# Moving the softmax division from the probabilities to the attention output, and filling decay rows by DMA

## The diff under test

1. The exponentials go to the transposes undivided. The row sums of all 8 heads are gathered as columns of `rsum`; with the last head's transposes they are transposed too, DVE adds epsilon and takes the reciprocal, and they are stored to `rden_dram`. For each block, two DMAs broadcast them over 64 partitions each into `r_den`, and DVE multiplies `x_raw` by it before the split.
2. The decay is no longer made by GpSimd from a row and a column. `ncum` is written to DRAM once per query tile, less the value at the tile's first row (a shift of the whole row, which the softmax cancels), and each tile's rows in `prob` are filled by a broadcasting DMA. GpSimd only adds the mask on the diagonal block.

```diff
+    "load_ncum": ([-1.58], [-1.6]),     # was [-2.05], [-1.6]
-    "decay": ([-1.45, -1.35, -1.25], [-1.0, -0.95]),
+    "mask": ([-1.3], [-1.0]),
-    "norm": ([-0.2], [0.05]),
+    "den_rows": ([0.64], [0.34]),       # after the last head only
+    "store_den": ([0.75], [0.45]),
-X_HIGH, X_LOW = (5.8, 0.7), (2.6, 0.0)
+R_LOAD = 4.2
+X_NORM, X_HIGH, X_LOW = (3.0, 0.75), (2.7, 0.7), (2.2, 0.0)
             def load_ncum(b, j):
-                ge(sp, s_decay, tiles(b, j - 1))
-                sp.dma_start(ncum_row[:, j % 2, 0:kw], ncum_dram[bass.ds(row(b, j), 1), 0:kw].to_broadcast([P, kw]))
-                sp.dma_start(cum_col[:, j % 2, :], ccol_dram[:, bass.ds(row(b, j), 1), :].rearrange("p a t -> p (a t)"))
+                ge(sp, s_tr, 2 * (number(b, j) - 1))
+                for i in PASS_TILES[pass_of(j)]:
+                    m, k = ROWS[i], KEYS[i]
+                    sp.dma_start(prob[0:m, j % 2, OFF[i]:OFF[i] + k],
+                                 ncum_dram[bass.ds(row(b, j), 1), i, 0:k].to_broadcast([m, k]))
+            def store_den(b, j):
+                sp.wait_ge(s_den, halves(b, j) + 1)
+                for h in range(H):
+                    sp.dma_start(rden_dram[bass.ds(b + (j >= H), 1), h // 2, h % 2, i0:i0 + nt, :].rearrange("a t s -> (a t) s"),
+                                 den_row[nt * h:nt * h + nt, :])
+            def load_r(b, t):
+                sp.wait_ge(s_den_st, 16 * H * T)
+                ge(sp, s_xnorm[-1], T - 1)
+                for two in range(2):
+                    src = rows[bass.ds(b + t // 2, 1), :, two, s0:s0 + BLK].to_broadcast([D, KC, BLK])
+                    sp.dma_start(r_den[D * two:D * two + D, :, :], src)
             def turn(b, j, g):
-                    pe.wait_ge(s_norm, n + 1)
+                    pe.wait_ge(s_exp, tiles(b, j) + len(PASS_TILES[pass_of(j)]))
+                if g == 0 and j % H == H - 1:
+                    last = nc.tensor.transpose(ps_t[:, g, DEN_AT:DEN_AT + P], rsum[:, pass_of(j), :], ident[:, :])
-                if kind == "norm":
-                    nc.vector.tensor_scalar(rden[...], rsum[...], EPS, None, ALU.add)
-                    nc.vector.reciprocal(rden[...], rden[...])
-                    for i in PASS_TILES[p]:
-                        last = nc.vector.tensor_scalar(t, t, rden[0:ROWS[i], buf, i:i + 1], None, ALU.mult)
+                if kind == "den_rows":
+                    nc.vector.tensor_scalar(t, ps_t[0:DEN[p], 0, DEN_AT:DEN_AT + P], EPS, None, ALU.add)
+                    nc.vector.reciprocal(t, t)
+            def x_norm(T, part):
+                nc.vector.tensor_tensor(x_raw[:, k0:k1, :], x_raw[:, k0:k1, :], r_den[:, k0:k1, :], ALU.mult)
-                if kind == "decay":
-                    nc.gpsimd.tensor_tensor(t, ncum_row[0:m, buf, 0:KEYS[i]], cum_col[0:m, buf, i:i + 1].to_broadcast([m, KEYS[i]]), ALU.add)
-                    nc.gpsimd.tensor_tensor(t, t, causal[0:m, 0:m], ALU.add)
+                if kind == "mask":
+                    for i in PASS_TILES[p]:
+                        nc.gpsimd.tensor_tensor(t, t, causal[0:m, 0:m], ALU.add)
             # once, at the start
-            nc.vector.tensor_scalar(ncum[:, 0:S], f_sb[:, :], -1.0 / SCALE, None, ALU.mult)
+            for i in range(QT):
+                last = nc.vector.tensor_scalar(ncum[:, i, :], f_sb[:, :], f_sb[:, P * i:P * i + 1], -1.0 / SCALE,
+                                               ALU.subtract, ALU.mult)
```

More of the change, by code:

```diff
@@ L69 @@
 ]
+DEN = [len(tiles_of) * H for tiles_of in PASS_TILES]
+DEN_MAX = max(DEN)
+DEN_AT = 3 * P
 GCOLS = [[sum(ROWS[i] for _, _, members in group for i in members) for group in groups] for groups in GROUPS]
@@ L164, in pass_steps @@
     p = pass_of(j)
-    return [(time + at * slot, (kind, j, PASS_TILES[p][i] if kind in ("decay", "score", "reduce", "exp") else i))
-            for kind, times in WHEN.items() for i, at in enumerate(times[p]) if kinds is None or kind in kinds]
+    return [(time + at * slot, (kind, j, PASS_TILES[p][i] if kind in ("score", "reduce", "exp") else i))
+            for kind, times in WHEN.items() for i, at in enumerate(times[p])
+            if (kinds is None or kind in kinds) and (kind not in ONCE or j % H == H - 1)]
 def in_order(steps):
@@ L228, in turn_steps @@
         for part in range(len(X_PARTS)):
-            steps += [(end - X_LOAD[part], ("load_x", blk + 1, part)), (end - X_HIGH[part], ("x_high", blk + 1, part)),
+            steps += [(end - X_LOAD[part], ("load_x", blk + 1, part)), (end - X_NORM[part], ("x_norm", blk + 1, part)),
+                      (end - X_HIGH[part], ("x_high", blk + 1, part)),
                       (end - X_LOW[part], ("x_low", blk + 1, part))]
+        steps.append((end - R_LOAD, ("load_r", blk + 1, 0)))
     if blocks == 2:
@@ L256, in attention_feed_forward @@
         w_lo = sb("w_lo", [P, FC, 2 * DM], F32R)
+        with ExitStack() as early:
+            f_sb = sb("f_sb", [NH, S], scope=early)
+            logf = sb("logf", [NH, S], scope=early)
+            zero_row = sb("zero_row", [NH, S], scope=early)
+            ncum = sb("ncum", [NH, QT, S], scope=early)
         x_raw = sb("x_raw", [P, KC, BLK])
+        r_den = sb("r_den", [P, KC, BLK])
         x_hi = sb("x_hi", [P, KC, BLK], F32R)
@@ L288, in attention_feed_forward @@
         nmax = sb("nmax", [P, 2, QT])
[L289 to L296, removed]
+        rsum = sb("rsum", [P, 2, P])
+        den_row = sb("den_row", [DEN_MAX, P])
         pt_hi = sb("pt_hi", [P, 2, max(map(max, GCOLS))], F32R)
@@ L315, in attention_feed_forward @@
         s_vhi, s_vlo = sem("v_hi_ready"), sem("v_lo_ready")
-        s_dec0, s_decay = sem("decay_filled"), sem("decay_masked")
+        s_decay = sem("decay_masked")
         s_score, s_ttr, s_exp = sem("score_ready"), sem("score_reduced"), sem("exp_ready")
-        s_den, s_rden, s_norm = sem("den_ready"), sem("rden_ready"), sem("prob_ready")
+        s_den0, s_den, s_den_st = sem("den_copied"), sem("den_ready"), sem("den_stored")
+        s_r_in, s_xnorm = sem("r_den_in"), [sem(f"x_norm_ready{part}") for part in range(len(X_PARTS))]
         s_tr, s_pthi, s_ptlo = sem("turned"), sem("pt_hi_ready"), sem("pt_lo_ready")
@@ L352, in into, with fills @@
             return per_load // 2 * NPASS * b + per_load // 2 * (H + j - j % 2) + per_load
+        def fills(b, j):
+            per_half = [len(tiles_of) * 16 * H // 2 for tiles_of in PASS_TILES]
+            before = 0 if j >= H else -per_half[1]
+            return sum(per_half) * b + (sum(per_half) + before + 16 * len(PASS_TILES[pass_of(j)]) * (j % H // 2 + 1))
         def w_low_wait(eng, c):
@@ L404, in store_x @@
                 sp.dma_start(dst, x_head[:, j % 2, q0 - first:q1 - first]).then_inc(s_xst[h], 16)
+            def store_den(b, j):
+                sp.wait_ge(s_den, halves(b, j) + 1)
+                tiles_of = PASS_TILES[pass_of(j)]
+                nt, i0 = len(tiles_of), tiles_of[0]
+                for h in range(H):
+                    sp.dma_start(rden_dram[bass.ds(b + (j >= H), 1), h // 2, h % 2, i0:i0 + nt, :].rearrange("a t s -> (a t) s"),
+                                 den_row[nt * h:nt * h + nt, :]).then_inc(s_den_st, 16)
+            def load_r(b, t):
+                T = 2 * b + (1 + t)
+                sp.wait_ge(s_den_st, 16 * H * T)
+                ge(sp, s_xnorm[-1], T - 1)
+                s0 = BLK * (t % 2)
+                rows = rden_dram.rearrange("b k two t s -> b k two (t s)")
+                for two in range(2):
+                    src = rows[bass.ds(b + t // 2, 1), :, two, s0:s0 + BLK].to_broadcast([D, KC, BLK])
+                    sp.dma_start(r_den[D * two:D * two + D, :, :], src).then_inc(s_r_in, 16)
             def x_raw_free(T, part):
@@ L465, in step @@
                     load_x1(b, j, i)
+                if kind == "store_den":
+                    store_den(b, j)
+                if kind == "load_r":
+                    load_r(b, j)
                 if kind == "store_y":
@@ L474, in _ @@
                     step(what, -1)
+            load_r(-1, 2)
             with sp.Fori(0, B - 1) as b:
@@ L590, in _ @@
             pe.wait_ge(s_ident, 1)
[L591 to L594, removed]
             for what in first_batch_steps():
@@ L700, in _ @@
                     w_high(what[1])
-                elif what[0] == "x_high":
-                    x_high(1, what[2])
                 elif what[0] in WHEN:
                     attention_step(what, -1)
-            x_high(1, 1)
+            for part in range(len(X_PARTS)):
+                x_high(1, part, normed=True)
             def turn_of_loop(b, blocks):
@@ L757, in attention_step @@
                                                    accum_out=nmax[0:m, buf, i:i + 1]).then_inc(s_ttr, 1)
-                if kind == "norm":
[L759 to L764, removed]
-                    for i in PASS_TILES[p]:
-                        t = prob[0:ROWS[i], buf, OFF[i]:OFF[i] + KEYS[i]]
```

(27 more changed lines are left out.)

62 lines of the change are left out of this document (26 added, 36 removed).

## The program it belongs to

```python
cum = np.cumsum(np.log(np.clip(f, 0.0001, 1.0)), axis=-1)
scores = np.matmul(q, k.transpose(0, 1, 3, 2)) / np.sqrt(D)
scores = np.where(causal, -1e9, scores + cum[:, :, :, None] - cum[:, :, None, :])
attn = np.exp(scores - np.max(scores, axis=-1, keepdims=True))
attn = attn / (np.sum(attn, axis=-1, keepdims=True) + 1e-09)
x = np.matmul(attn, v).transpose(0, 2, 1, 3).reshape(B * S, H * D)
h = x @ w_in                                   # layer 1
x = (np.maximum(h, 0) + alpha * np.minimum(h, 0)) @ w_out
h = x @ w_in2                                  # layer 2
g = np.where(h >= 1, h, np.where(h <= -1, 0, (h + 1) ** 2 / 4))
out = g @ w_out2
```

## The kernel as it stood

| | |
|---|---|
| runs | 1197.32, 1194.43, 1196.76 us (median 1196.76) |
| span of the profiled execution | 1190.4 us |
| PE busy | 1088.7 us (91%) |
| DVE busy | 797.9 us (67%) |
| GpSimd busy | 622.2 us (52%) |
| ScalarE busy | 491.1 us (41%) |
| DMA queue, share of 16 engines | 26.2% |

### Profiler output for the unedited kernel

How to read it: one execution, slowest core, us unless ns; L and a number is a source line. 1 busy time by engine, 2 the same in 40 slices (tenths; PEclk the granted TensorE clock), 3 DMA queues, 4 the chain that set the end, 5 groups by cost and what they waited for, 6 DMA issues and landing times.

```text
span 1190.4 us, 23857 instructions
## 1 busy us (share of the span) xinstructions
PE 1088.7 (91%) x7525; PEld 1031.6 (87%) x7525; DVE 797.9 (67%) x1820; ACT 491.1 (41%) x1156; POOL 622.2 (52%) x757
## 2 busy tenths in 40 slices
PE   3559999998999998999998999989999999999998
PEld 2448888986888997888997789989999999999998
DVE  5987787957687967887968863575555445555444
ACT  5663445533444543454534431443333222333222
POOL 5767558747557747668747542763233332323322
PEclk9757999998889999999998989999999999999999
DMA  7662324332324332324332305320010101101000
GB/s 212 186 179 66 93 75 121 86 93 77 92 62 114 101 87 88 93 75 126 93 101 79 85 27 189 111 71 24 17 40 0 40 0 40 40 0 40 0 20 20
DMA packets 57072, 91.12 MB, mean 77 GB/s; under 512 B 15952, under 2 KB 37456, under 8 KB 56976
## 3 DMA queue, kind: packets, MB, share of 16 engines
q1 hardware_dynamic: 56976, 89.94, 26.2%
HBM read 75.60 MB, written 14.16 MB: 75 GB/s over the span
## 4 chain that ended last, share of the span: by engine, by line
PE 54%; issue 16%; POOL 14%; DVE 12%; DMA 2%; ACT 1%; POOLq 0%; DVEq 0%; SPq 0%; ACTq 0%
PE ps_u L561 25%; PE ps_u L575 24%; POOL prob L896 5%; DVE prob L767 4%; PE ps_t L526 4%; POOL prob L900 3%; POOL g_lo L914 2%; POOL k_lo L882 2%; DVE pt_lo L772 1%; DVE g_tmp L783 1%; POOL v_st L887 1%; DVE prob L756 1%; POOL x_lo L905 1%; DVE q_st L742 1%; DMA cum_col<-ccol_scratch 1%
## 5 line engine op out<-in xcount | busy, mean ns | idle before, releaser
L914 POOL TENSOR_TENSOR g_lo<-g_tmp,g_hi 128x288 fp32r<-128x288 f32 x256 | 210.9, 828 | 406.2 <-ACT g_hi L663 406.1
L561 PE MATMUL ps_u<-x_hi,w_hi 128*128 128x288 f32 x1024 | 314.8, 307 | 14.0 <-POOL w_lo L925 7.6
L575 PE MATMUL ps_u<-g_hi,w_hi 128*128 128x288 f32 x1024 | 311.9, 305 | 1.8 <-POOL g_lo L914 1.7
L561 PE MATMUL ps_u<-x_lo,w_hi 128*128 128x288 f32 x1024 | 309.7, 302 | 0.0
L561 PE MATMUL ps_u<-x_hi,w_lo 128*128 128x288 f32 x1024 | 308.8, 302 | 0.0
L575 PE MATMUL ps_u<-g_hi,w_lo 128*128 128x288 f32 x1024 | 306.8, 300 | 0.0
L575 PE MATMUL ps_u<-g_lo,w_hi 128*128 128x288 f32 x1024 | 303.4, 296 | 0.0
L561 PEld LDWEIGHTS ps_u<-x_hi,w_hi 128*128 128x128 f32 x1024 | 199.4, 195 | 19.2 <-issue 11.3
L575 PEld LDWEIGHTS ps_u<-g_hi,w_hi 128*128 128x128 f32 x1024 | 196.5, 192 | 4.3 <-POOL g_lo L914 1.9
L561 PEld LDWEIGHTS ps_u<-x_lo,w_hi 128*128 128x128 f32 x1024 | 199.8, 195 | 0.3
L561 PEld LDWEIGHTS ps_u<-x_hi,w_lo 128*128 128x128 f32 x1024 | 199.8, 195 | 0.0
(11 more groups left out here) (58 smaller groups left out, 1620.0 us busy)
## 6 DMA issues: line engine op xcount, KB each, us to landing
qk_raw<-qk SPq DMA_DIRECT2D x128, 192.0 KB, 3.3
w_stage<-w SPq DMA_DIRECT2D x32, 512.0 KB, 4.7
ncum_row<-ncum_scratch SPq DMA_DIRECT2D x32, 288.0 KB, 3.3
ncum_row<-ncum_scratch SPq DMA_DIRECT2D x32, 192.0 KB, 3.0
v_raw<-v SPq DMA_DIRECT2D x32, 160.0 KB, 3.4
y_scratch<-y_sum SPq DMA_DIRECT2D x8, 576.0 KB, 3.3
y<-y_sum SPq DMA_DIRECT2D x8, 576.0 KB, 3.1
x_raw<-x_scratch SPq DMA_DIRECT2D x8, 432.0 KB, 3.5
```

The costliest lines, as they stand in the source:

```text
L561: last = nc.tensor.matmul(ps_u[:, u % 2, 0:BLK], w[:, fc, P * k:P * k + P], x[:, k, :], start=(k == 0 and x is x_hi and w is w_hi), stop=( ...
L575: last = nc.tensor.matmul(ps_u[:, u % 2, 0:BLK], w[:, fc, DM + P * m:DM + P * m + P], x[:, c, :], start=(c == 0 and w is w_hi and x is g_h ...
L914: nc.gpsimd.tensor_tensor(g_lo[:, fc % HALF, :], g_tmp[:, fc % RING, :], g_hi[:, fc % HALF, :].bitcast(F32), ALU.subtract).then_inc(s_glo, 1)
```

## A guess before measuring

It took DVE to bound the first batch and TensorE to be nearly always busy from 170 us on. From 1196.8 us it took 12, added 2 and 3, then took 12 and 4: 1174 us, range 1154 to 1190.

## On the chip

The edit cost 1.9% of the run time.

The changed kernel takes 1214.16 us (median of 4 runs, 1210.73 to 1216.47) against 1195.6 us of the kernel before on the same chip: a ratio of 1.0192, 95% interval 1.0149 to 1.0235. It is slower by 1.9%; the profiled execution's span is 1212.8 us against 1190.4 us.

What follows compares the result with a forecast made beforehand.

Steps and rivals of the forecast that it cites:

- the head (up to the first feed-forward product) 7 us shorter: Before the loop: 12 us gained from less DVE work, less 2 us at the start and 3 us for the sums.
- the loop 16 us shorter: In the layer-1 loop: 12 us gained from the probabilities' shorter wait, plus 4 us between 88 and 170 us.
- The first batch is bound by DVE: From 25 to 85 us DVE sets the pace; about 20 us less DVE work was booked as 12 us gained.
- The start costs 2 us: Before 25 us, fills of several rows and five subtractions replace a row, a column and one multiply: 2 us lost.
- the sums 3 us at the end of the first batch: There x waits for the sums' trip by DMA and a multiply before its split: 3 us lost.
- The fills' and boundaries' losses in the loop: Late fills and x's multiply near block boundaries halve the gain from TensorE's 24.5 us wait, leaving 12 us.
- The loop's start, up to 170 us: Between 88 and 170 us the change was booked to gain 4 us.
- The strongest other side: Fills miss the mask's turn in most of 56 loop passes, holding DVE 1 us each: 1204 us; slower had chance 0.07.

## Review

### Why the prediction was wrong

The prediction was 1174 us (1154 to 1190) with 0.88 on faster; the kernel came out at 1214 us, 1.9% slower. **The main cause is that the DMA fills of `prob` land after the mask's turn.** A fill may start only when the transposes of two passes before have freed its buffer. One fill takes over 3 us to land, and the three of a pass 0 took 4.6 us in the one followed; the mask, and DVE's in-order reduction behind it, wait for them, and TensorE's feed-forward products wait for DVE (19.5 us). With no division anywhere, the fills made the kernel 61 us slower (1105.9 to 1166.5 us): 16 us before the first feed-forward product, 42 us in the three blocks that carry pass 0. In the changed kernel these blocks took 87.5 us instead of 75.9. With the first use of the filled rows moved a quarter of a slot later they took 75.3 us and the kernel 1177 us; with a third buffer, so that the fills start earlier, it took 1176 us; in both, TensorE's wait of 19.5 us was gone. With the fills alone, and the division left on the probabilities, the kernel was 3.3% slower than before. What the fills still cost when they start early, 25 us, was not taken apart.

**The second cause is the sums' own way.** With no division at all, the kernel with fills took 1166.5 us, against 1214 us with the sums stored, broadcast and multiplied: 3.8 percent of the kernel before. A part of it is the eight small stores one after the other in the in-order queue: joined into one, they gained 17 us in the kernel that has the sums but not the fills, and 7 to 15 us, not clear of noise, in the changed kernel (1199.4 us).

By place, the forecast had the head (up to the first feed-forward product) 7 us shorter and it became 14.4 us longer; it had the loop 16 us shorter and it became 7 us longer. Both misses are about as large. Step by step:

- *The first batch is bound by DVE, so removing 20 us of its work gains 12.* The place was read rightly: DVE fell from 28.98 to 18.27 us in the first 30 us window and by 22 us in both. Without the division and with nothing in its stead, the first feed-forward product came 8.3 us earlier (88.7 to 80.4), and GpSimd's decay, busy for 29.06 of 30 us, was then the limit. The forecast took ScalarE and DMA, the next by busy time, as the next limit. With the fills it was a wait, and this step failed: late fills were charged to the loop only, at nothing in the head. There GpSimd waited 33.7 us for them, in each of the eight passes, and TensorE 25.9 us for DVE's reduction (9.5 before); the product came at 96.4 us without any division and at 103.1 us in the changed kernel.
- *The start costs 2 us, the sums 3 us at the end of the first batch.* The start was sized about rightly: the first exponential began at 16.6 us instead of 15.6. The sums' term was half of what it measured, some 7 us (96.4 to 103.1). At the other block boundaries the sums had no price of their own, only a place among the reasons for halving the loop's gain; with the head's they cost 46 us.
- *The fills' and boundaries' losses in the loop take half of a gain of 24.5 us.* This step failed too, in both directions. The visible wait is not what the division costs: without it the kernel took 1105.9 us, 83 us less. TensorE showed 94% busy in the loop before and 99% without the division, but passed 6.5 and 7.1 matmuls per us. With the multiplies kept on an idle tile that nothing waits for, it took 1146.2 us, so about half of the cost was the chain and the rest DVE's time. And the loss was not "half of the gain" but a size of its own: the fills cost 61 us and the sums 46 over the whole kernel.
- *The loop's start, up to 170 us, gains 4 us.* The loop's first block took 93.7 us instead of 102.2: this gain was larger than booked.
- *The strongest other side, that the fills land after the mask's turn, hold DVE back and come to 1204 us.* The mechanism was named rightly and given 7%. Its condition could be checked in the diff: pass 0's fills were put 0.28 of a slot ahead of the mask. A slot of pass 0 is a tenth of a block, 7.6 us before and 8.8 after, so the room was 2.1 to 2.5 us, for a transfer that took 3.3 us. GpSimd waited for fills in all 24 passes 0 of the loop: not a risk, but the rule. In pass 1 the room was 0.6 of a slot, about 5 us, and there the fills cost nothing (86.2 us a block with and without them). The price, 1 us in each of 56 passes, came near the 58 us of head and loop together by luck: it was 1.7 us in each pass 0 of the loop, none in pass 1, and 16 us in the head, where none was booked.

The ledger, in ratios to the kernel before: division gone, 0.929; with fills, 0.981 (+5.2 points); with the sums' chain, 1.019 (+3.8). Taking the division away is worth 7%, and the two things put in its place cost 9%.

The better version is the first part alone with one store for the sums: the decay stays with GpSimd, the sums are broadcast into the buffer of x's low part. It took 1134.6 us, 4.1% faster than the kernel before; moving the scaling 0.6 steps later as well gave 1131.5 us, not told apart from it.

### What to carry to other kernels

When a DMA takes over what an engine did, write down three times before anything else: when its buffer is free, when the consumer needs it, and how long such a transfer takes in the trace. If the last is longer than the gap between the first two, the consumer, and every in-order engine behind it, waits each time; a later first use or one more buffer buys the room. That an engine waits is not yet a cost: follow the wait to the engine that sets the pace. Judge a "busy" TensorE by instructions per microsecond against the same mix of work in a kernel without the suspect, and not by its busy share. Test a change of two parts as four corners: here one part alone was worth 2.7% and hid behind the other's loss.

### What the runs showed of the hardware

A DVE subtraction of two SBUF tiles took much longer in most cases where GpSimd worked at the same time. The one that makes q's low part has the same form and work in all kernels. Groups by form in the kernel before:

```profile
L742 DVE TENSOR_TENSOR q_st<-qk_raw,q_st 64x192 fp32r<-64x192 f32 x32 | 41.2, 1288 | 8.3 <-issue 5.3 <-ACT k_hi L627 2.2
```

and without the division:

```profile
L739 DVE TENSOR_TENSOR q_st<-qk_raw,q_st 64x192 fp32r<-64x192 f32 x32 | 21.4, 668 | 22.1 <-ACT k_hi L626 16.4 <-issue 5.2
```

It took 1288 ns and then 668 ns. In the trace of the kernel before, the 5 of the 32 that no GpSimd instruction overlapped took 355 ns, the other 27 took 1461 ns on average. Overlap alone does not decide: without the division some took 355 ns beside GpSimd's work on v, and the wider form, 64x384, kept its time (725 and 756 ns). "SBUF — State Buffer" of the Trainium skill, section "Who interferes with whom", says that a DVE instruction with two SBUF inputs contends with a GpSimd instruction that reads SBUF. The 355 and 1461 ns agree with that; no run isolated it. The division, which reads one SBUF tile, took 1407 ns for 64x576 beside GpSimd's decay and 1006 ns in the kernel with fills, where GpSimd has less to do; why is not shown.

Eight DMA issues of 1 to 1.5 KB in a row in an in-order queue took 2.55 us, one of the same data 0.82 us. Joining them in the program's eight places was worth 17 us of kernel time (1151.6 to 1134.6 us), where the shorter issues alone add up to 14 us.

The granted clock did not tell TensorE's pace in the first batch. In the kernel after it stood at 1.00 (the 2.4 GHz level) from 25 to 85 us, yet six transposes took 1.48 us at 59.87 us and 0.82 us at 237.68 us. In the kernel before, with a granted clock of 0.56 from 55 to 85 us, six such transposes took 1.54 us at 58.66 us. So the same work took nearly the same time at a recorded 0.56 and at a recorded 1.00. TensorE was busy for 18 of 30 us in the first batch and nearly always later. Why the record and the durations differ there stays open.
